# One kernel, three edits: attention products spread over three tiles, an expert tile in another order, and a new opening

## The chip, the cores and the metric

One Trainium2 chip, one of its cores. The metric is the device time of one execution in microseconds (us), as the median of several runs. The profile shows one further execution by the hardware profiler. PE is TensorE (PEld its weight loads), DVE VectorE, ACT ScalarE, POOL GpSimd, SP SyncE, which here only issues DMAs.

## What is computed

```python
# attention: B, H, S, D = 4, 8, 1152, 64
q_pool = q.reshape(B, H, S // 2, 2, D).mean(axis=3)
scores = scale * np.matmul(q_pool, k.transpose(0, 1, 3, 2))
scores = scores - np.max(scores, axis=-1, keepdims=True)
attn = np.exp(scores); attn = attn / (np.sum(attn, axis=-1, keepdims=True) + 1e-09)
x = np.matmul(attn, v)                     # then to (2304, 512)
# feed-forward 512 -> 2048 -> 512 with an ELU
h = x @ w_in
x = np.where(h > 0.0, h, np.exp(np.minimum(h, 0.0)) - 1.0) @ w_out
# eight experts, top one of each token, 512 -> 1024 -> 512 with a ReLU
expert_idx = np.argmax(xn @ en.T / tau, axis=1)
out[mask] = gate_w[mask, None] * (np.maximum(x[mask] @ w1[e], 0.0) @ w2[e])
```

All inputs and outputs are fp32. The kernel keeps that precision by splitting each operand into a high part (rounded to fp32r, the one-pass format of TensorE) and the rest, and adding three products.

## The kernel before

**Attention.** The 32 heads go in 16 pairs. A pair has nine query tiles of 128 rows (`TILES`), s = 0 to 8; tile 4 (`MIX`) holds rows of both heads. In the PE program (`pair`) the work between two tiles forms a slot. Slot s has: the last 128 columns of the scores of tile s (L608, after the exponential of tile s-1 is done), eight transposes of the probabilities of tile s-1 (`transpose_p`, L647), the first 1024 columns of the scores of tile s+1, one round of three transposes that prepares q or k of a coming pair (`transpose_kq`, L595), a ninth transpose, and products of v with transposed probabilities (`product`, L633) into the one bank `out_ps`. The products come in four groups (`GROUPS`) of nine keys each; a key is two matmuls, of 256 columns in groups 0 and 3 and 320 in groups 1 and 2. `AV_FIRST` and `AV_LAST` say in which slot a group does its first five keys and its last four: slot 3 has five keys of group 0, slot 4 four, slot 5 none, slots 6, 7 group 1, slots 8, 0 group 2, slots 1, 2 group 3. The first of each part's keys (`EARLY_KEYS`) goes ahead of the preparing round.

ACT rounds the transposed probabilities (`high`, L423), takes the exponential (L461) and copies the prepared round (L438). DVE subtracts the rounded part (`rest`, L510), takes the maximum of the first 1024 columns of the next tile (`max_own`, L516), joins it with the last 128 (L551), adds a finished group (`add_low`, L526) and inverts the row sums (`invert`, L531 and L533, at the end of slot 1). The inverse is transposed by PE with the last keys of group 0 and copied by DVE (`copy_inv`, L539); SP sends it out and back as a broadcast (`scale_out`), POOL multiplies (`scale`, L285), SP stores. POOL also splits q, k and v of the coming pairs (`split_kq`, L367 to L378, `split_v`, L391, L393). SP is one queue, in the order of its `pair`: `mix`, `load_kq`, `load_v`, `swap`, `scale_out`. Two probability banks `tp` alternate: the second four transposes of a slot wait for the last `rest` of the tile before.

**Opening.** SP loads k, q of pair 0, the expert embedding and tau, k, q of pair 1, then v. DVE splits k and q of pair 0 as a whole, normalises the embedding, splits k and q of pair 1 and v of pair 0. PE transposes nine rounds through two banks, ACT copies each, SP swaps the halves of q into `qTs` by DMA, and only then `main_scores(0, 0, 0)` starts (it waits for nine copies and the swap).

**Feed-forward.** Six groups of 384 tokens; not touched.

**Experts.** The tokens are gathered in tiles of 128 rows by expert. The last group of the feed-forward overlaps with the choice of the experts, and `first_tile` of the experts. `order()` on DVE makes the table of tiles in a chain of small instructions, `columns()` another; `split_xT(1)`, which tile 1 needs, stands behind `order()`, and `split_hT(1, 0)` behind `columns()`. A tile (`tile`) on PE: 12 up matmuls to half 0 of the hidden row (L1684), nine to half 1, four transposes of half 0 (L1676), the last three up matmuls, four transposes of the next tile's rows (L1657), eight down matmuls (L1690), four transposes of half 1, four, eight and four down matmuls. In the first tile of an expert ACT rounds and DVE and POOL subtract the coming expert's weights (L902, L908), in eight chunks.

## Time and profile before

| | |
|---|---|
| three runs, median | 1258.08 us (1256.65 to 1262.06) |
| the profiled execution, its own time | 1258.32 us |
| its span, first to last instruction | 1256.2 us |
| busy: PE, DVE, ACT, POOL | 96%, 70%, 55%, 33% of the span |
| mean granted TensorE clock | 0.996 |
| attention, up to the last product | until 564 us |
| feed-forward, and the choice of the experts | 566 to 988 us |
| expert tiles | 988 to 1251 us |

PE is busy nearly everywhere by the profile, whose matmuls overlap, so its idle time is small and its busy time isn't a lower bound; where a slot takes longer than the same work elsewhere tells more.

### The profile page before, as it was taken

Reading aid. Unit: us, or ns where it says so; the run is one execution under the profiler, and the core shown is the slowest. Engines: PE = TensorE matmul, PEld = TensorE weight load, DVE = VectorE, ACT = ScalarE, POOL = GpSimd, SP = SyncE. Lnnn points to the kernel's source line nnn. Section 1 sums busy time; section 2 is a strip of 40 time slices with the busy share of each in tenths; the row PEclk is TensorE's granted clock in tenths of the full one; section 3 lists DMA queues with packets and bytes.
Section 4 is the critical chain, followed back from the end, with each engine's and each line's share of the span. In section 5 each row is a group of like instructions: output and inputs, shape, how many; then the busy total and the mean of one; then the engine's idle time right before and its main releaser. Section 6 shows DMA issues by size and latency. Waiting matters only on the chain.

```text
span 1256.2 us, 23756 instructions
## 1 busy us (share of the span) xinstructions
PE 1210.0 (96%) x7169; PEld 1062.4 (85%) x7170; DVE 879.6 (70%) x1870; ACT 687.4 (55%) x1349; POOL 412.6 (33%) x321
## 2 busy tenths in 40 slices
PE   5999999999999999989999999999999999999998
PEld 4888888888898888878989898989888777888876
DVE  6888898888888888886465666666596755352264
ACT  4888888888888888774322222222243434242244
POOL 1344444444443432102322222222234233242244
PEclk9999999999999999999999999999999999999999
DMA  7333434444444443135310101010042443333141
GB/s 205 94 94 104 113 106 115 121 112 119 114 121 121 121 121 84 45 112 187 126 51 1 50 0 50 0 50 0 7 159 97 129 156 108 106 104 109 50 151 42
DMA packets 70209, 117.92 MB, mean 94 GB/s; under 512 B 6896, under 2 KB 36736, under 8 KB 70162
## 3 DMA queue, kind: packets, MB, share of 16 engines
q1 hardware_dynamic: 66050, 106.84, 28.5%
q0 software_dynamic: 4112, 10.50, 2.6%
q8 instruction: 24, 0.39, 0.1%
q14 instruction: 23, 0.19, 0.0%
HBM read 79.19 MB, written 15.84 MB: 76 GB/s over the span
## 4 chain that ended last, share of the span: by engine, by line
PE 50%; DVE 2%; DMA 1%; issue 1%; POOL 0%; ACT 0%; SPq 0%; DVEq 0%; POOLq 0%
PE y_ps L1626 16%; PE hid L1611 15%; PE y_ps L1690 9%; PE hid L1684 9%; PE y_ps L1676 1%; PE hid L1657 1%; DMA rs_dram<-inv_rows 0%; POOL g_l L1139 0%; DVE ended L1516 0%; DMA inv_bc<-rs_dram 0%; PE log_ps L1670 0%; DVE wo L134 0%; PE slot_ps L844 0%; PE log_ps L1690 0%; POOL x_out L285 0%
## 5 line engine op out<-in xcount | busy, mean ns | idle before, releaser
L510 DVE TENSOR_TENSOR pT_l<-tp,pT_h 128x512 fp32r<-128x512 f32 (+1 forms) x432 | 229.6, 553 | 58.4 <-ACT pT_h L423 53.6
L423 ACT ACTIVATE pT_h<-tp 128x512 fp32r<-128x512 f32 (+1 forms) x432 | 204.9, 495 | 88.2 <-PE tp L647 84.2
L647 PE MATMUL tp<-ident,prob 128*128 128x128 f32 x1296 | 209.0, 281 | 4.8 <-DVE pT_l L510 2.0
L1139 POOL TENSOR_TENSOR g_l<-g_f,g_h 128x384 fp32r<-128x384 f32 x96 | 103.2, 1075 | 310.0 <-ACT g_h L1197 309.8
L1228 ACT ACTIVATE ex<-hid 128x384 f32<-128x384 f32 x96 | 47.2, 492 | 266.3 <-PE hid L1611 266.3
L1611 PE MATMUL hid<-x_h,wi 128*128 128x384 f32 x672 | 186.9, 339 | 0.0
L1626 PE MATMUL y_ps<-wo,g_h 128*128 128x512 f32 x576 | 180.5, 395 | 2.1 <-POOL g_l L1139 1.3
L461 ACT ACTIVATE prob<-sc,neg_max 128x1152 f32<-128x1152 f32 x144 | 176.1, 1223 | 5.1 <-DVE negated L551 5.1
L516 DVE TENSOR_REDUCE own_max<-sc 128x1 f32<-128x1024 f32 x144 | 175.1, 1216 | 4.0 <-PE sc L608 2.9
L633 PE MATMUL out_ps<-pT_h,v_hl 128*128 128x256 f32 (+1 forms) x576 | 170.4, 313 | 1.2 <-DVE x_raw L526 1.1
L633 PE MATMUL out_ps<-pT_l,v_hl 128*128 128x256 f32 (+1 forms) x576 | 160.2, 295 | 0.0
L647 PEld LDWEIGHTS tp<-ident,prob 128*128 128x128 f32 x1296 | 142.9, 141 | 20.1 <-issue 13.2
L608 PE MATMUL sc<-kT,qT 128*128 128x512 f32 (+1 forms) x384 | 145.3, 378 | 10.2 <-ACT prob L461 9.2
L608 PE MATMUL sc<-kT,qTs 128*128 128x512 f32 (+1 forms) x384 | 137.6, 359 | 0.0
L1611 PEld LDWEIGHTS hid<-x_h,wi 128*128 128x128 f32 x672 | 122.8, 188 | 2.8
L1626 PEld LDWEIGHTS y_ps<-wo,g_h 128*128 128x128 f32 x576 | 105.7, 188 | 22.8 <-POOL g_l L1139 4.0
L633 PEld LDWEIGHTS out_ps<-pT_h,v_hl 128*128 128x128 f32 x576 | 111.7, 194 | 7.2 <-issue 1.6
L1389 DVE TENSOR_SCALAR ex<-ex 128x384 f32<-128x384 f32 x96 | 42.0, 437 | 104.7 <-ACT ex L1228 104.1
L633 PEld LDWEIGHTS out_ps<-pT_l,v_hl 128*128 128x128 f32 x576 | 108.9, 189 | 5.5
L1611 PE MATMUL hid<-x_l,wi 128*128 128x384 f32 x336 | 113.1, 336 | 0.0
L1626 PE MATMUL y_ps<-wo,g_l 128*128 128x512 f32 x288 | 112.2, 390 | 0.0
L1684 PE MATMUL hid<-we_parts,xT_h 128*128 (+1 forms) x336 | 107.6, 402 | 3.7 <-DVE xT_l L1449 2.0
(254 smaller groups left out, 2161.0 us busy)
## 6 DMA issues: line engine op xcount, KB each, us to landing
we_raw<-in_moe_w_dram SPq DMA_DIRECT2D x48, 512.0 KB, 4.1
qTs<-qT SPq DMA_DIRECT2D x32, 320.0 KB, 4.1
stage_k<-in_k_dram SPq DMA_DIRECT2D x16, 576.0 KB, 4.5
stage_q<-in_q_dram SPq DMA_DIRECT2D x16, 576.0 KB, 6.1
v_raw<-in_v_dram SPq DMA_DIRECT2D x16, 576.0 KB, 6.8
k_mix<-kT SPq DMA_DIRECT2D x32, 288.0 KB, 3.3
y_dram<-y_sb SPq DMA_DIRECT2D x7, 768.0 KB, 3.6
inv_bc<-rs_dram SPq DMA_DIRECT2D x32, 144.0 KB, 2.9
```

The lines of the kernel that those rows point to most:

```text
L423: nc.scalar.activation(pT_h[:, j:j + n, at:at + P], bank(odd, r)[:, 0:n * P].rearrange("p (j n) -> p j n", n=P), ACT.Copy).then_inc(high_d ...
L461: nc.scalar.activation(prob[(par + s) % 2][:, :], sc[:, SC_AT[(par + s) % 2]:SC_AT[(par + s) % 2] + S], ACT.Exp, bias=neg_max[:, s:s + 1], ...
L510: nc.vector.tensor_tensor(pT_l[:, j:j + n, at:at + P], bank(odd, r)[:, 0:n * P].rearrange("p (j n) -> p j n", n=P), pT_h[:, j:j + n, at:at ...
L516: nc.vector.tensor_reduce(out, sc[:, first:first + sum(n for col, n in parts)], AX.X, ALU.max, negate=True).then_inc(done, 1)
L608: last = nc.tensor.matmul(out, x, k_part, start=m == 0, stop=m == len(terms) - 1)
L633: last = nc.tensor.matmul(out_ps[:, 0:n], v_hl[par][:, head, j, :], x[:, j, at:at + n], start=j == 0 and m == 0, stop=j == NK - 1 and m == 1)
L647: last = nc.tensor.transpose(bank(buf, r)[:, n * P:(n + 1) * P], prob[buf][:, j * P:(j + 1) * P], ident[:, :])
L1139: nc.gpsimd.tensor_tensor(g_l[:, b, :], g_f[:, b, :], g_h[:, b, :], ALU.subtract).then_inc(g_split, 1)
L1611: last = nc.tensor.matmul(out, w, x[:, k, :], start=m == 0, stop=m == len(terms) - 1)
L1626: last = nc.tensor.matmul(y_ps[t][:, :], x[:, b, cols], w, start=fc == 0 and m == 0, stop=fc == FC - 1 and m == 2)
L1684: last = nc.tensor.matmul(h_ps[n][:, :], x[:, k, :], weights.up(off, low, k, n), start=k == 0 and m == 0, stop=k == DC - 1 and m == 2)
L1690: last = nc.tensor.matmul(o[:, :], x[:, c, :], weights.down(off, low, c), start=c == 0 and x is hT_h and low == 0, stop=c == EC - 1 and x ...
```

## The change

Three parts, which share no line.

1. **Products.** `AV_FIRST` and `AV_LAST` become one table `AV`. Group 0 goes over three slots: keys 0 and 1 in slot 3, 2 to 5 in slot 4, 6 to 8 in slot 5. The other groups stay. `copy_low`, `add_low`, the transpose of the inverse and `copy_inv` follow one slot later. `invert` moves from the end of slot 1 to slot 4 (`INVERT_AT`), behind L551.

2. **Experts.** PE does all up matmuls, then the transposes of half 0, of the next rows and of half 1, then all 24 down matmuls; ACT's ReLUs come together, ahead of the roundings. `split_xT(1)` moves into `order()`, `columns()` is split in two around the `split_hT` of tile 1. The gather of the gates of tile 0 moves behind the gather of tile 1 on POOL. The subtractions of the first two chunks of an expert's weights go ahead of the table entries on DVE.

3. **Opening.** SP loads q of pair 0 first, then k by heads, q and k of pair 1, v. ACT issues the loads of embedding and tau on its own queue, at its start. The first scores stand behind five of ten rounds (rounds 0, 3, 4, 5 and one of swapped q, from `q_turned`), in more banks; the other rounds follow. ACT rounds k of pair 0, DVE splits q of both pairs in three pieces; k of pair 1 and v of pair 0 go to POOL. The embedding is normalised and transposed in the first slots. A small exponential ahead of all loads ACT's table.

```diff
-    AV_FIRST = {3: (0, 0), 6: (1, 0), 8: (2, 0), 1: (3, 1)}
-    AV_LAST = {4: (0, 0), 7: (1, 0), 0: (2, 1), 2: (3, 1)}
+    AV = {3: (0, 0, range(0, 2)), 4: (0, 0, range(2, 6)), 5: (0, 0, range(6, NK)), 6: (1, 0, range(0, 5)), 7: (1, 0, range(5, NK)),
+          8: (2, 0, range(0, 5)), 0: (2, 1, range(5, NK)), 1: (3, 1, range(0, 5)), 2: (3, 1, range(5, NK))}
+    AV_LAST = {s: (g, back) for s, (g, back, keys) in AV.items() if NK - 1 in keys}
+    INVERT_AT = 4
...
+                    if s == INVERT_AT and not start:
+                        invert(i - 1, 1 - par)
...
-                    if s == 1 and not start:
-                        invert(i - 1, 1 - par)
...
+            sp.dma_start(q_raw[0][:, :, :], q_v[0]).then_inc(first_q_loaded[0], 16)
+            for h in range(2):
+                sp.dma_start(k_raw[0][:, h, :], k_v[h]).then_inc(first_k_loaded[h], 16)
+            sp.dma_start(q_raw[1][:, :, :], q_v[1]).then_inc(first_q_loaded[1], 16)
+            sp.dma_start(k_raw[1][:, :, :], k_v[2:4, :, :].rearrange("h p n -> p h n")).then_inc(kq_loaded[1], 16)
             load_v(0, 0)
...
             nc.gpsimd.memset(zero_row, 0.0).then_inc(zeroed, 1)
+            split_second_k(pool, nc.gpsimd)
+            split_v(pool, nc.gpsimd, 0, 0)
             two_pairs(pool, pair)
...
+            act.dma_start(emb, expert_emb[:, :]).then_inc(emb_loaded, 16)
+            act.dma_start(norm[:, 4:5], tau[0:1, 0:1].broadcast_to([E, 1])).then_inc(emb_loaded, 16)
             act.wait_ge(emb_loaded, 32)
             nc.scalar.activation(emb_sq, emb, ACT.Square, accum_out=norm[:, 0:1]).then_inc(squared, 1)
             act.wait_ge(squared, 1)
             nc.scalar.activation(norm[:, 1:2], norm[:, 0:1], ACT.Sqrt).then_inc(rooted, 1)
+            act.wait_ge(rooted, 1)
+            nc.scalar.activation(norm[:, 6:7], norm[:, 1:2], ACT.Exp, scale=-1.0)
+            act.wait_ge(first_summed, 1)
+            nc.scalar.activation(q_turned[:, :, D:2 * D], q_sum[:, 0:ROUND_KQ, :], ACT.Copy, scale=0.5 * D ** -0.5).then_inc(first_high, 1)
+            first_high_k(0)
+            first_copy(0, 0)
+            act.wait_ge(turned, 1)
+            nc.scalar.activation(qTs[0][:, 0:RC], tp[1][:, 0:RC], ACT.Copy).then_inc(turned_copied, 1)
+            for n in (1, 2, 3):
+                first_copy(n, FIRST_ROUNDS[n])
+            first_high_k(1)
+            for n in range(4, 9):
+                first_copy(n, FIRST_ROUNDS[n])
             copy_kq(1, 0, tp[1][:, 0:RC], 1)
...
+            sum_q(0, slice(0, ROUND_KQ), 1).then_inc(first_q_split, 1)
+            dve.wait_ge(first_q_split, 1)
+            V.tensor_copy(q_turned[:, :, 0:D], q_hl[0][:, 0:ROUND_KQ, D:2 * D]).then_inc(first_q_split, 1)
+            split_first_k(0)
+            sum_q(0, slice(ROUND_KQ, TILES), 2).then_inc(first_q_split, 1)
+            dve.wait_ge(first_q_split, 3)
+            dve.wait_ge(first_high, 1)
+            sum_q(1, slice(0, TILES), 3).then_inc(first_q_split, 1)
+            split_first_k(1)
...
             def tile(j, off, s):
                 pe.wait_ge(xT_split, j + 1)
                 up(off, 0, range(DC), s).then_inc(up_ready, 1)
-                up(off, 1, range(DC - 1))
+                up(off, 1, range(DC)).then_inc(up_ready, 1)
                 transpose_h(j, 0)
-                up(off, 1, range(DC - 1, DC)).then_inc(up_ready, 1)
                 transpose_rows(j + 1)
+                transpose_h(j, 1)
                 pe.wait_ge(o_ready, j)
                 down_tile(o_ps, j, off, s)
...
                 link(V.tensor_reduce(table_f[:, FIRST:FIRST + SLOTS + 1], earlier[:, :, :], AX.X, ALU.add))
+                split_xT(1)
...
-                columns()
+                begin_columns()
                 split_hT(1, 0)
+                split_hT(1, 1)
                 split_xT(2)
-                split_hT(1, 1)
+                end_columns()
```

## Rows read from the trace of the kernel before

**Rows 1.** The page: busy us, share of the span and instructions of each engine.

```profile
PE 1210.0 (96%) x7169; PEld 1062.4 (85%) x7170; DVE 879.6 (70%) x1870; ACT 687.4 (55%) x1349; POOL 412.6 (33%) x321
```

**Rows 2.** Stretches (us; PE, PEld, DVE, ACT, POOL busy; clock): slots 3-6, pair, 15 pairs.

```profile
367.61:371.86 4.25, 4.17 (x33) 3.72 (x31) 4.02 (x8) 3.76 (x9) 4.17 (x3) 1.00 0.08 24
371.86:375.34 3.48, 3.48 (x30) 3.26 (x29) 2.56 (x6) 2.54 (x5) 3.32 (x4) 1.00 0.00 0
375.34:378.72 3.38, 2.89 (x22) 2.11 (x19) 3.33 (x9) 3.14 (x8) 2.32 (x1) 1.00 0.01 1
378.72:382.89 4.17, 4.11 (x29) 3.71 (x29) 3.68 (x8) 3.44 (x8) 1.08 (x1) 1.00 0.24 71
357.10:390.31 33.21, 32.58 (x240) 29.55 (x239) 28.78 (x62) 27.73 (x58) 14.14 (x9) 1.00 0.42 114
53.42:555.45 502.03, 489.26 (x3543) 440.53 (x3541) 438.67 (x916) 413.48 (x863) 190.21 (x121) 1.00 0.39 109
```

**Rows 3.** Timeline of PE, same pair: start, duration, instruction, idle before.

```profile
371.14 0.28 PE L633 MATMUL out_ps<-pT_h,v_hl 128*128 128x256 f32 x1
371.26 0.28 PE L633 MATMUL out_ps<-pT_l,v_hl 128*128 128x256 f32 x1
...
376.58 0.47 PE L608 MATMUL sc<-kT,qT 128*128 128x512 f32 x1
...
378.72 0.33 PE L608 MATMUL sc<-kT,qT 128*128 128x128 f32 x1 [0.49 <-ACT prob L461]
...
380.07 0.47 PE L608 MATMUL sc<-kT,qT 128*128 128x512 f32 x1
...
383.88 0.48 PE L608 MATMUL sc<-kT,qT 128*128 128x512 f32 x1
```

**Rows 4.** Timeline of DVE, same pair, slot 4.

```profile
373.44 1.29 DVE L510 TENSOR_TENSOR pT_l<-tp,pT_h 128x512 fp32r<-128x512 f32 x2 [0.73 <-ACT pT_h L423]
```

**Rows 5.** The first instruction of `invert`: its line in all pairs (ns).

```profile
L531 DVE TENSOR_SCALAR row_den<-row_sum x16: 161/416/1456, 63.1 to 560.0; 128x9 f32<-128x9 f32 x16
```

**Rows 6.** Timeline of another pair, DVE and POOL at the end of slot 1.

```profile
464.92 1.44 POOL L367 TENSOR_TENSOR q_sum<-stage_q 128x576 f32<-128x576 f32 x1 [14.62 <-DMA stage_q<-in_q_dram]
464.94 1.46 DVE L531 TENSOR_SCALAR row_den<-row_sum 128x9 f32<-128x9 f32 x1
```

**Rows 7.** Timeline of POOL in the pair of Rows 2.

```profile
369.00 2.71 POOL L373 TENSOR_TENSOR k_hl<-stage_k,k_hl 128x1152 fp32r<-128x1152 f32 x1
```

**Rows 8.** Timeline of the opening.

```profile
6.93 0.76 DVE L367 TENSOR_TENSOR q_sum<-stage_q 128x576 f32<-128x576 f32 x1 [4.71 <-DMA stage_q<-in_q_dram]
7.05 0.63 ACT L475 ACTIVATE prob<-prob 8x512 f32<-8x512 f32 x1 [4.93 <-DMA emb_norm<-in_moe_tau_dram]
...
9.09 0.20 ACT L477 ACTIVATE emb_norm<-emb_norm 8x1 f32<-8x1 f32 x1
...
22.81 1.22 ACT L461 ACTIVATE prob<-sc,neg_max 128x1152 f32<-128x1152 f32 x1 [3.50 <-DVE negated L551]
```

**Rows 9.** Timeline of PE, expert tile 1.

```profile
996.68 0.73 PE L1684 MATMUL hid<-we_parts,xT_h 128*128 128x512 f32 x2 [1.99 <-DVE xT_l L1449]
...
1008.52 1.20 PE L1690 MATMUL y_ps<-we_parts,hT_l 128*128 128x512 f32 x4 [1.30 <-DVE hT_l L1454]
```

**Rows 10.** A stretch of expert tile 1, columns as in Rows 2.

```profile
997.60:1001.20 3.60, 3.60 (x11) 2.84 (x10) 3.23 (x12) 2.17 (x4) 1.57 (x2) 0.55 0.31 74
```

**Rows 11.** Timeline of DVE in `columns()`, tile 1.

```profile
1003.12 3.23 DVE L1516 TENSOR_TENSOR ended<-begun,most 1x256 f32<-1x256 f32 x1
```

**Rows 12.** Timeline of PE, two further expert tiles.

```profile
1082.04 2.10 PE L1690 MATMUL y_ps<-we_parts,hT_h 128*128 x8
...
1092.22 0.61 PE L1684 MATMUL hid<-we_parts,xT_h 128*128 x2
...
1093.26 0.72 PE L1684 MATMUL hid<-we_parts,xT_h 128*128 x2
...
1094.40 2.10 PE L1690 MATMUL y_ps<-we_parts,hT_h 128*128 x8
```

More of the change, by code:

```diff
@@ L325, in pair @@
                 if not last:
-                    sp.wait_ge(kq_split, i + 1)
+                    if first and par == 0:
+                        sp.wait_ge(first_q_split, 3)
+                        sp.wait_ge(first_k_split, 2)
+                    else:
+                        if first:
+                            sp.wait_ge(first_q_split, 4)
+                        sp.wait_ge(kq_split, i)
                     load_kq(i + 2, par)
@@ L586, in transpose_kq @@
             def transpose_kq(i, par, u, out):
-                if u == 0:
-                    pe.wait_ge(kq_split, i + 1)
+                if isinstance(i, int) and i < 1:
+                    if u < 3:
+                        pe.wait_ge(first_q_split, 1 if u == 0 else 3)
+                    else:
+                        pe.wait_ge(first_k_split, (u - 3) // 3 + 1)
+                elif isinstance(i, int) and i < 2:
+                    if u == 0:
+                        pe.wait_ge(first_q_split, 4)
+                    if u == 3:
+                        pe.wait_ge(kq_split, 1)
+                elif u == 0:
+                    pe.wait_ge(kq_split, i)
                 for n in range(ROUND_KQ):
@@ L630, in product @@
                         pe.wait_ge(o_added, G)
+                    else:
+                        pe.wait_ge(emb_copied, 1)
                 for j in keys:
@@ L650, in multiply @@
             def multiply(i, par, s, start, T, part):
-                if s in AV_FIRST and not (start and s < 3):
-                    g, back = AV_FIRST[s]
-                    if g == 0:
+                if not (start and s < 3):
+                    g, back, keys = AV[s]
+                    if g == 0 and 0 in keys[part]:
                         pe.wait_ge(v_split, i + 1)
-                    product(4 * (i - back) + g, g, (par + back) % 2, KEYS_A[part], T - 2)
-                if s in AV_LAST and not (start and s < 3):
-                    g, back = AV_LAST[s]
-                    product(4 * (i - back) + g, g, (par + back) % 2, KEYS_B[part], None, i - 1 if g == 0 and not start else None)
+                    product(4 * (i - back) + g, g, (par + back) % 2, keys[part], T - 2, i - 1 if g == 0 and not start else None)
             def pair(i, par, first, last):
@@ L678, in pair @@
                     multiply(i, par, s, start, T, slice(0, EARLY_KEYS))
+                    if start and s == 1:
+                        transpose_emb()
                     if before:
@@ L1039, in most_entry, with all_tiles @@
             return eng.value_load(most_rows[0:1, n:n + 1], min_val=0, max_val=high)
-        def all_tiles(eng, tile, last_tile):
+        def all_tiles(eng, tile, last_tile, begin=lambda off, s: None):
             eng.wait_ge(table_ready, 1)
@@ L1295, in _ @@
             root(GT * KNOWN, 2 * GT)
+            relu(0, 1)
             round_hT(0, 0)
-            relu(0, 1)
             round_hT(0, 1)
             round_xT(1)
+            round_w = lambda chunks: [weights.round(act, 1, weights.size, c) for c in chunks]
+            round_w(range(0, 2))
             gate_exponent(2 * GT, 2)
-            tile(1, 0, 0)
+            relu(1, 0)
+            round_w(range(2, 3))
+            relu(1, 1)
+            round_hT(1, 0)
+            round_hT(1, 1)
+            round_xT(2)
+            round_w(range(3, weights.CHUNKS))
             all_tiles(act, tile, last_tile)
@@ L1538, in tile, with begin @@
                 split_w(weights.DVE_CHUNKS[5:])
+            def begin(off, s):
+                for c in weights.DVE_CHUNKS[0:2]:
+                    weights.subtract(dve, V, s + 1, weights.size - off, c)
             def last_tile(j, off, s):
@@ L1585, in _ @@
             order()
-            split_xT(1)
             next_ids(2, col + 2)
@@ L1664, in transpose_y, with logits @@
                 last.then_inc(yT_ready, 1)
-            def logits():
-                for t in range(GT):
+            def logits(tiles):
+                for t in tiles:
                     pe.wait_ge(yT_copied[t], 1)
@@ L1705, in down_tile @@
             def down_tile(o, j, off, split=None):
-                down_high(o, j, off, 0, split)
-                transpose_h(j, 1)
-                down_low(o, j, off, 0)
-                down_high(o, j, off, 1, split)
-                down_low(o, j, off, 1).then_inc(down_ready, 1)
+                for n in range(HALVES):
+                    down_high(o, j, off, n, split)
+                    last = down_low(o, j, off, n)
+                last.then_inc(down_ready, 1)
             def first_tile():
@@ L1748, in last_tile @@
                 up(off, 0, range(DC), s).then_inc(up_ready, 1)
[L1749 removed]
+                up(off, 1, range(DC)).then_inc(up_ready, 1)
                 transpose_h(j, 0)
[L1751 removed]
+                transpose_h(j, 1)
                 pe.wait_ge(o_ready, j)
```

203 lines of the change are left out of this document (132 added, 71 removed).

## The prediction

> **What bounds the kernel now.** I read the page first: PE is busy for 1210 us of a span of 1256.2 [rows 1]. That leaves at most 46 us of plain idle time, so a gain must come from slots in which PE's work is stretched, or from the ends. Three timelines show where that is.
>
> First the attention, by stretches. One pair of heads takes 33.21 us and fifteen pairs take 502.03, or 33.47 each [rows 2]. The slots differ: 4.25 us in slot 3, which has five keys of products and the three-term scores of the mixed tile, 3.48 in slot 4, 3.38 in slot 5, which has no products at all, 4.17 in slot 6 [rows 2]. A key costs two matmuls; their starts stand 0.12 us apart (371.26 less 371.14 [rows 3]; 256 columns at 2.4 GHz are 0.107), and I take 0.237 us a key of group 0. Slot 5 saves three or four such keys against its neighbours and yet is no shorter: something else limits it. Two limits can be read off.
>
> The ACT limit: from the end of the eight transposes (376.58, where the next scores start) to the next slot (378.72) pass 2.14 us, and PE idles 0.49 of them for the exponential [rows 3]. The DVE limit: the transposes of a slot wait for the last `rest` of the tile before. They ended 4.72 us after the start of the slot before (376.58 less 371.86), and again 4.73 (380.07 less 375.34); where nothing holds them they end 0.99 after their own slot's start (383.88 less 382.89) [rows 2, 3]. So a slot has E = the later of (own start + 0.99) and (start of the slot before + 4.72), and its end is E plus its work, or E + 2.14 if that is later. The same walk gives the old pair as 33.2, as measured.
>
> Second, the opening: the first exponential starts at 22.81 [rows 8]. Third, expert tile 1: PE idles 1.99 and 1.30 us for two subtractions of DVE that stand behind chains of small instructions [rows 9]. The other tiles have a period of 12.36 us (1094.40 less 1082.04) with no idle time shown [rows 12].
>
> **Part 1, products.** Slot 3 loses three keys: 4.25 - 0.71 = 3.54. Slot 4 keeps four but loses the inverse's transpose (0.14 as an estimate, one 128-column transpose with its load): 3.34. Its successor's transposes are then held until 3.34 + 1.38 = 4.72 after its start, so slot 5 is 1.38 + its work (1.35 without products, three keys 0.71, the inverse 0.14): 3.58. Slot 6 was held for 1.35 instead of 0.99 [rows 2, 3]; with a slot before it of 3.58 it is held for 1.14 at most, so 3.95 or less; the walk gives 3.89. Sum 14.35 against 15.28 [rows 2]: **0.93 us a pair, 14.9 us** for 16. Bounds: 0.7 a pair (11) if the hold grows by 0.1 in two slots, 1.2 (19) if there is no hold at all and slot 5 takes 3.2. The copies and additions of group 0 move to slot 6 with the work that hid them in slot 5; group 1's first key comes some 2.1 us into slot 6, after that addition at about 1.6, so this wait stays covered by 0.5 us.
>
> SP's queue is the one passed: `scale_out` ends one slot, about 3.4 us, later, and `mix`, `load_kq` and `load_v` of the next pair stand behind it. I find `mix` about 1 us later against the slots than now, and its data are wanted four slots on. Cost nothing; if that cover were gone, 1 us a pair.
>
> `invert` moves. Its first instruction takes 0.161 us at best, 1.456 at worst, 0.416 in the median [rows 5]. In the long case it started 0.02 us after a subtraction of POOL and ended 0.04 after it [rows 6]: it waits for POOL's whole instruction. In slot 1 that happened in about half of the pairs, and the pairs average 0.26 us over the clean one [rows 2]: **4.0 us** over fifteen, which the move gives back. But in slot 4 POOL is busy 3.32 of 3.48 us [rows 2], so now nearly every pair collides. DVE has 0.73 us idle there [rows 4], and the two instructions need about 0.4 of it. With `mix` 1 us later and slots 3 and 4 starting as worked out, I place `invert` near the end of the subtraction that took 2.71 [rows 7], with 0.8 us of it left: 0.8 + 0.3 - 0.73 = about 0.35 us a pair, **5.3 us lost**. Bounds: nothing (POOL between two instructions) and 2.2 us a pair (POOL just begun), 33 us. Part 1 together: 14.9 + 4.0 - 5.3 = **13.6**.
>
> The Trainium skill has the rule for this on its page SBUF — State Buffer, section Who interferes with whom: a DVE instruction in a 2-port mode or with two inputs in SBUF blocks fully against one of GpSimd that reads SBUF, and whichever starts first holds the ports to its end. By this rule, the trace agrees: 1.46 us for an instruction of 0.16, ended with POOL's.
>
> **Part 2, experts.** The chain of tile 1: its first up matmuls start at 996.68 [rows 9]. Half 1's transposes now come ahead of the down matmuls, so `order()` starts some 2 us sooner, the next rows are transposed four matmuls earlier (0.9), and `split_xT(1)` no longer waits for the chain's tail (about 0.6). I expect the start about 2.1 earlier, and 1.3 from the second wait [rows 9], which goes as `split_hT(1, 0)` no longer stands behind the instruction of 3.23 us [rows 11]. About 1 us after the idle 1.99 us the granted clock is 0.55 for 3.60 us [rows 9, 10], nearly the 1.2 GHz level instead of 2.4: 3.60 x 0.45 = 1.6 us more than at full clock. With only a short wait left I expect full clock here. Sum 2.1 + 1.3 + 1.6 = **5.0**; bounds 2 (one of the three fails to come) and 7. Each further tile: three switches from transposes to matmuls become one (two matmuls take 0.72 after transposes, 0.61 otherwise [rows 12]), 0.2 to 0.3 gained; half 1's transposes must now wait for its ReLU (0.2) and the down matmuls for the rounding behind it (0.1). Net 0, within 0.1 a tile, 2 us over nineteen.
>
> **Part 3, opening.** Free of other waits: q lands about 5.2, as the two loads landed at 6.93 [rows 8] and half the bytes are gone. The embedding, on a queue of its own, should land at 4.5 (bounds 3.5 and 7.05, the present time [rows 8]). ACT then needs 2.24 us to the end of the square root (7.05 to 9.29 [rows 8]) and, for the exponential's table, an estimated 1.5 more: 8.25. Rounding, split, transposes and copies of half of k take about 3.8, so the scores start at 12 and end at 14.1. Behind them ACT copies six more rounds, some 0.45 each and 0.6 until the first can start, ahead of the first exponential in its program. That one so starts at 17.4 instead of 22.81 [rows 8]: 5.4 gained. Against this, POOL now splits k of pair 1 and v of pair 0 from about 10.4: two subtractions of 2.71 [rows 7] and two roundings, put at half, about 8 us in all, while DVE still has four to six instructions with inputs in SBUF. Each waits for one of POOL's as in [rows 6]. If they take turns throughout, DVE's last one (`split_first_k(1)`, on which rounds 6 to 8 wait, and behind them the first exponential) ends at about 20.8 and the exponential starts at 23.4, 0.6 later than now. Between 17.4 and 23.4, I take 21.3, nearer to turns, as the row shows whole waits: **1.5 gained**, bounds -1 and +5.4.
>
> [...]
>
> **Sum.** 13.6 + 5.0 + 1.5 = 20.1. The profiled execution took 1258.3 on its own time (the median is 1258.1): **1238**.
>
> **The rivals.** A measurement of this kernel tells 0.5% (6.3 us) from no change.
> (a) The forecast, all three with partial collisions: 1238, own range 1231 to 1245. Chance 0.6.
> (b) No collisions: POOL's phase in slot 4 leaves `invert` free, and the opening gets its whole 5.4: 14.9 + 4.0 + 5.0 + 5.4 = 29, 1229. For it: half of the pairs were clean before; against it: POOL's 3.32 of 3.48. Chance 0.18.
> (c) Slots 3 to 5 are all held by the DVE loop at 3.6 to 3.8: the keys fill idle time but shorten little, 3 us instead of 14.9; total 3 + 4.0 - 5.3 + 5.0 + 1.5 = 8: 1250. For it: slots with quite different work take about the same; against it: PE is busy 4.17 of 4.25 us in slot 3 [rows 2], so its keys are on the path. Chance 0.12.
> (d) The other side: `invert` meets the beginning of POOL's 2.71 us in every pair: 2.2 us lost in fifteen pairs, 33, and 14.9 + 4.0 + 5.0 + 1.5 - 33 = -7.6: 1266. It decides from 25.4 / 15 = 1.7 us a pair. Against it: my phase would have to be 1.5 us off in all of them. Chance 0.04.
> (e) Experts slower: each of the nineteen further tiles waits 0.4 us more for the rounding of half 0, 8 us: 1238 + 8 = 1246. Chance 0.06.
>
> The range that holds 8 in 10 leaves (d), most of (c) and the lower half of (b) out: 1228 to 1249. Faster by over 0.5%: (a), (b), (e) and two thirds of (c), 0.92; the same: the rest of (c) and a milder (d), 0.05; slower 0.03.
>
> **What would show it.** After: slots of a pair near 3.5, 3.3, 3.6, 3.9, the pair near 32.6 with collisions and 32.3 without; L531 (now in slot 4) with a median near 1 us; in slot 5 hardly any wait of PE for the exponential; tile 1 without the 1.99 and 1.30 and no slow matmuls; tiles of 12.3 to 12.4; the first exponential near 21. I am wrong if the pair stays above 33, if L531 takes over 2 us in most pairs, or if the tiles pass 12.6.

## The result, and the profile after

The changed kernel takes **1251.5 us** (median of 5 runs, 1250.4 to 1253.7) against 1258.1: a ratio of 0.9945 (95% interval 0.9926 to 0.9964), 6.6 us less. The forecast was 1238, its range 1228 to 1249. The sign was right, a third of the gain came, and the time fell outside the range.

The page after: busy time of each engine, to be read against [rows 1].

```profile
PE 1206.2 (97%) x7172; PEld 1064.8 (85%) x7173; DVE 870.2 (70%) x1868; ACT 687.3 (55%) x1354; POOL 421.6 (34%) x325
```

PE is 3.8 us less busy and the span 6.5 shorter (1249.7 against 1256.2). The time is found by laying the two timelines beside each other at six marks: the first exponential, the last exponential of the attention, the first down product of the feed-forward, the first up product of the experts, and the up products of tiles 1 and 2.

| stretch | before | after | gained | forecast |
|---|---|---|---|---|
| start to first exponential | 22.81 | 24.08 | -1.27 | +1.5 |
| first to last exponential | 532.64 | 525.08 | +7.56 | +13.6 |
| last exponential to first down product of the feed-forward (the seam) | 19.05 | 24.20 | **-5.15** | 0 |
| to the experts' first up product | 402.23 | 401.78 | +0.45 | 0 |
| to tile 1's first up product | 19.95 | 18.67 | +1.28 | +2.1 |
| tile 1's up to tile 2's up | 15.63 | 12.59 | +3.04 | +2.9 |
| to the end of the span | 243.89 | 243.30 | +0.59 | 0 |

The last three rows, the experts, gave 4.9 of a forecast 5.0, but not by the forecast's parts: 0.8 is missing in the first and 0.6 came in the last, where nothing was forecast. The first three rows, in which the forecast was off by more, are taken in turn, with the lines that show them.

**The slots.** Slots 3 to 6 of an undisturbed pair after, columns as in [rows 2] (length, busy PE, PEld, DVE, ACT, POOL, clock, DMA):

```profile
298.60:302.16 3.56, 3.48 (x27) 3.00 (x25) 3.42 (x8) 3.10 (x7) 3.39 (x3) 1.00 0.30 72
302.16:306.02 3.86, 3.60 (x30) 3.21 (x28) 3.69 (x9) 3.28 (x7) 3.78 (x4) 1.00 0.00 0
306.02:309.33 3.31, 3.31 (x27) 2.83 (x25) 2.76 (x7) 2.78 (x7) 3.23 (x2) 1.00 0.00 0
309.33:313.50 4.17, 4.10 (x30) 3.71 (x29) 4.17 (x10) 3.83 (x9) 0.45 (x1) 1.00 0.00 1
```

14.90 us against 15.28 [rows 2] and a forecast 14.35. Slots 5 and 6 together take 7.48, forecast 7.47; slots 3 and 4 take 7.42, forecast 6.88. So the miss sits in slot 4. Another undisturbed pair of the changed kernel, what PE, ACT and DVE do from slot 3's scores of the mixed tile to the end of slot 4's transposes (slot 3 starts at 165.91, slot 4 at 169.49):

```profile
165.91 0.22 PE L708 MATMUL sc<-kT,qT 128*128 128x128 f32 x1
...
167.17 0.71 PE L708 MATMUL sc<-kT,q_own 128*128 128x512 f32 x2
167.72 0.40 PE L708 MATMUL sc<-k_mix,q_rest 128*128 128x512 f32 x1
167.96 0.63 PE L708 MATMUL sc<-kT,q_own 128*128 128x512 f32 x2
168.43 0.40 PE L708 MATMUL sc<-k_mix,q_rest 128*128 128x512 f32 x1
168.67 0.28 PE L745 MATMUL out_ps<-pT_h,v_hl 128*128 128x256 f32 x1
...
168.90 0.38 PE L695 MATMUL tp<-ident_r,k_hl 128*128 128x128 f32 x3
...
170.66 0.63 PE L759 MATMUL tp<-ident,prob 128*128 128x128 f32 x4 [0.26 <-DVE pT_l L597]
171.04 0.48 PE L708 MATMUL sc<-kT,qT 128*128 128x512 f32 x1
```

```profile
169.53 0.49 ACT L477 ACTIVATE kT<-tp 128x384 fp32r<-128x384 f32 x1 [0.28 <-PE tp L759]
169.92 0.27 ACT L459 ACTIVATE pT_h<-tp 128x128 fp32r<-128x128 f32 x1
```

```profile
170.22 0.29 DVE L597 TENSOR_TENSOR pT_l<-tp,pT_h 128x128 fp32r<-128x128 f32 x1
```

The mixed tile's scores are six matmuls where another tile has four. Behind them stand one key, the transposes of k, ACT's copy of these (which idled 0.28 us for PE), ACT's rounding of the ninth block, DVE's `rest` of it, and then slot 4's second half of transposes, which idles 0.26. They end at 171.04, **5.13 us** after the start of slot 3, not 4.72 as in [rows 2, 3]. In the kernel before, slot 3 was itself 4.25 long [rows 2], and 4.25 + 0.99 is 5.24: a hold of 5.13 could not have been seen in it.

**`invert` in slot 4.** Its line after, ns least, median, most, answering to [rows 5]:

```profile
L618 DVE TENSOR_SCALAR row_den<-row_sum x16: 161/610/1396, 70.9 to 553.7; 128x9 f32<-128x9 f32 x16
```

One of the long ones, and the instruction of POOL beside it:

```profile
203.52 1.40 DVE L618 TENSOR_SCALAR row_den<-row_sum 128x9 f32<-128x9 f32 x1
```

```profile
202.20 2.69 POOL L399 TENSOR_TENSOR k_hl<-stage_k,k_hl 128x1152 fp32r<-128x1152 f32 x1
```

It ends at 204.92 and POOL's at 204.89. In all thirteen pairs in which it takes more than 0.17 us it ends 0.02 to 0.04 us after an instruction of POOL. The median rose from 0.416 to 0.610, and the interval of two exponentials around it, 3.48 when undisturbed, was 3.5 to 4.34 in nine of the fifteen pairs. Added up, pairs 1 to 14 stand 3.9 us above fourteen undisturbed ones, where before they stood 4.5 above.

**The opening.** DVE and POOL in the opening after:

```profile
10.82 1.50 DVE L560 TENSOR_TENSOR q_sum<-stage_q 128x384 f32<-128x384 f32 x1
12.35 2.73 DVE L562 TENSOR_SCALAR q_hl<-q_sum 128x384 fp32r<-128x384 f32 x1
15.12 1.38 DVE L564 SCALAR_TENSOR_TENSOR q_hl<-q_sum,q_hl 128x384 fp32r<-128x384 f32 x1
16.53 3.06 DVE L560 TENSOR_TENSOR q_sum<-stage_q 128x576 f32<-128x576 f32 x1
19.62 0.75 DVE L562 TENSOR_SCALAR q_hl<-q_sum 128x576 fp32r<-128x576 f32 x1
```

```profile
10.51 1.40 POOL L410 CAST k_hl<-stage_k 128x1152 fp32r<-128x1152 f32 x1 [8.38 <-DMA stage_k<-in_k_dram]
11.99 2.87 POOL L412 TENSOR_TENSOR k_hl<-stage_k,k_hl 128x1152 fp32r<-128x1152 f32 x1
14.81 1.27 POOL L425 CAST v_hl<-v_raw 128x1152 fp32r<-128x1152 f32 x1
16.16 2.81 POOL L427 TENSOR_TENSOR v_hl<-v_raw,v_hl 128x1152 fp32r<-128x1152 f32 x1
```

Each of DVE's first four instructions here ends 0.2 to 0.6 us after one of POOL's, a little less than it takes by itself. L560 on 576 elements takes 3.06 us, on 384 it takes 1.50, and L562 on 384 takes 2.73; L562 on 576, when POOL is done, takes 0.75. The two engines took turns until POOL had finished, and ACT's first exponential came at 24.08.

**The seam, which the forecast did not have.** Before, then after: SP's load of x for the feed-forward, ACT's rounding of it, and PE's first feed-forward product.

```profile
552.63 0.49 SPq L92 DMA_DIRECT2D x_f<-xT_dram  x1
```

```profile
561.93 1.48 ACT L96 ACTIVATE x_h<-x_f 128x1536 fp32r<-128x1536 f32 x1
```

```profile
566.32 0.42 PE L1611 MATMUL hid<-x_h,wi_first_h 128*128 128x384 f32 x1 [2.09 <-PEq L189]
```

```profile
550.24 0.55 SPq L92 DMA_DIRECT2D x_f<-xT_dram  x1
```

```profile
559.66 1.48 ACT L96 ACTIVATE x_h<-x_f 128x1536 fp32r<-128x1536 f32 x1 [3.91 <-DMA x_f<-xT_dram]
```

```profile
564.06 0.66 PE L1749 MATMUL hid<-x_h,wi_first_h 128*128 128x384 f32 x1 [6.10 <-PEq L191]
```

The last exponential stands at 555.45 and at 549.16. So the load was issued 2.82 us ahead of it before, and is issued 1.08 behind it after: 3.9 us later in the attention's own time. The cause is in the first part of the change. The last key of group 0 now falls into slot 5, so the inverse's transpose does too, and `copy_inv` runs a slot later; on it hang, one after the other, the store of the row, its broadcast, POOL's `scale` and the store of its result. The load does not need that result: it brings the first 384 tokens, whose rows were stored pairs ago. But it stands behind all of this in SP's queue, and behind 2 MB of weights, which go the same way. It takes 9.4 us to land, where the median of the six such loads of the kernel is 4.8. ScalarE waits 3.91 us for the load, PE stands 6.10 us where it stood 2.09, and the clock that is granted afterwards is low for longer in this trace. The stretch from PE's first feed-forward product to the first down product, after and before:

```profile
564.06:573.36 9.30, 9.22 (x36) 8.93 (x37) 5.60 (x8) 5.43 (x8) 1.02 (x1) 0.68 0.68 226
```

```profile
566.32:574.50 8.18, 8.11 (x36) 7.81 (x37) 5.51 (x8) 5.42 (x8) 1.03 (x1) 0.79 0.63 216
```

0.68 for 9.30 us against 0.79 for 8.18, in both a part at 1.2 and the rest at 2.4 GHz: another 1.1 us.

### The profile page after: what moved, and what is told of

Same layout as the page of the kernel before. It is cut to its first block, busy times and chain, and to the rows that moved or that the text cites. A ratio compares the mean times of both kernels' runs of the same rounds, so it can differ in the third digit from the quotient of the medians.

```text
span 1249.7 us, 23779 instructions
## 1 busy us (share of the span) xinstructions
PE 1206.2 (97%) x7172; PEld 1064.8 (85%) x7173; DVE 870.2 (70%) x1868; ACT 687.3 (55%) x1354; POOL 421.6 (34%) x325
## 4 chain that ended last, share of the span: by engine, by line
PE 51%; DVE 2%; issue 1%; DMA 0%; ACT 0%; POOL 0%; DVEq 0%; POOLq 0%
PE hid L1749 16%; PE y_ps L1764 16%; PE y_ps L1829 8%; PE hid L1823 8%; PE y_ps L1815 1%; PE hid L1795 1%; DVE we_parts L1029 1%; DMA x_rows<-y_dram,in_ids 0%; PE log_ps L1808 0%; DVE hT_l L1585 0%; DVE o_sb L1605 0%; PE slot_ps L965 0%; DVEq L1157 0%; POOL g_l L1263 0%; DVE ended L1651 0%
## 5 line engine op out<-in xcount | busy, mean ns | idle before, releaser
L759 PE MATMUL tp<-ident,prob 128*128 128x128 f32 x1296 | 212.1, 281 | 8.7 <-DVE pT_l L597 5.2
L745 PE MATMUL out_ps<-pT_h,v_hl 128*128 128x256 f32 (+1 forms) x576 | 172.9, 315 | 1.2 <-DVE x_raw L613 1.1
L1823 PE MATMUL hid<-we_parts,xT_h 128*128 (+1 forms) x336 | 104.0, 391 | 0.5 <-DVE xT_l L1580 0.5
```

The source lines that it names most:

```text
L745: last = nc.tensor.matmul(out_ps[:, 0:n], v_hl[par][:, head, j, :], x[:, j, at:at + n], start=j == 0 and m == 0, stop=j == NK - 1 and m == 1)
L759: last = nc.tensor.transpose(bank(buf, r)[:, n * P:(n + 1) * P], prob[buf][:, j * P:(j + 1) * P], ident[:, :])
L1823: last = nc.tensor.matmul(h_ps[n][:, :], x[:, k, :], weights.up(off, low, k, n), start=k == 0 and m == 0, stop=k == DC - 1 and m == 2)
```

## The experiments

Four causes were put to the test, each on the changed kernel with one edit or two: the seam, the collisions of `invert`, the mixed tile's chain, and the turns in the opening. Two more runs put a part on the kernel before. Ratios below are to the kernel before, run on the same chip at the same time. Those runs of it had medians of 1259.3 to 1260.7, so I compare ratios, and give a difference between two kernels as the difference of ratios times 1258; of two intervals that is good to about 3 us. Stretches of the traces are exact to 0.1. This table has for each kernel the first exponential, the time from first to last, and the seam, all us:

| kernel | ratio (interval) | first exp. | attention | seam |
|---|---|---|---|---|
| before | 1 | 22.81 | 532.64 | 19.05 |
| changed | 0.9945 (0.9926 to 0.9964) | 24.08 | 525.08 | 24.20 |
| a_weights_ahead | 0.9884 (0.9868 to 0.9901) | 24.02 | 527.17 | **18.55** |
| b_weights_ahead | 1.0001 (0.9990 to 1.0012) | 22.55 | 531.56 | 19.08 |
| a_x_ahead | 0.9887 (0.9870 to 0.9903) | 24.11 | 523.01 | **19.06** |
| a_invert_slot0 | 0.9906 (0.9892 to 0.9921) | 23.80 | **521.02** | 23.82 |
| a_mixed_key_later | 0.9911 (0.9897 to 0.9925) | 24.10 | 522.49 | 22.67 |
| a_pool_held | 0.9878 (0.9860 to 0.9897) | **17.77** | 521.52 | 22.51 |
| b_experts | 0.9953 (0.9936 to 0.9970) | 22.69 | 533.47 | 19.19 |
| a_keys_5_4_0 | 0.9925 (0.9904 to 0.9946) | 23.84 | 527.17 | 20.44 |
| a_mixed_two_terms | 0.9886 (0.9865 to 0.9907) | 24.13 | 519.89 | 21.90 |
| a_three | 0.9850 (0.9830 to 0.9870) | 23.82 | 517.98 | 17.97 |
| a_all4 | **0.9806** (0.9789 to 0.9823) | 18.09 | 517.48 | 17.95 |
| a_all4_keys_2_3_4 | 0.9797 (0.9775 to 0.9818) | 17.79 | 517.38 | 19.08 |

### The seam

**a_weights_ahead.** In SP's program for the last pair, on the changed kernel:

```diff
+                if last and par:
+                    sp.wait_ge(kq_split, PAIRS - 1)
+                    for c in range(2):
+                        loads.load_w(sp, c)
                 if not (first and par == 0):
                     scale_out(sp, i - 1)
...
-            for c in range(2):
-                loads.load_w(sp, c)
             sp.wait_ge(x_stored, 16 * H // 2)
             loads.load_x(sp, 0)
```

> The changed kernel with one edit on SyncE: the first four weight chunks of the feed-forward are loaded in the last pair ahead of the scaling of pair 14, not behind it. The theory that the seam lost time (the row of inverses is copied 3.5 us later against the end of attention, so the load of x_f is issued 1.09 us after the last exponential, behind 2 MB of weights, and ScalarE waits 3.91 us for it) expects x_f issued 2 us sooner and landed some 4 us sooner still, the 6.10 us gap before the first feed-forward product down to 2 to 3 us, less of the 1.2 GHz restart behind it, and 1246 to 1248 us in all (3.5 to 5.5 faster than the changed kernel). The rival, that the gap is the change of program blocks and not the transfer, expects no change of the gap and 1251 us.

Measured: 0.9884, which is 7.7 us below the changed kernel's ratio (some 3 of it lie within the two intervals). PE's first feed-forward product and the stretch from it to the first down product:

```profile
562.66 0.41 PE L1750 MATMUL hid<-x_h,wi_first_h 128*128 128x384 f32 x1 [1.35 <-PEq L191]
```

```profile
562.66:569.74 7.08, 6.58 (x36) 6.29 (x37) 5.41 (x8) 5.54 (x8) 1.01 (x1) 1.00 0.60 199
```

The gap is 1.35 us in place of 6.10, ACT takes x with no wait, and the clock is at its full level from the first product, so that the stretch is 7.08 long instead of 9.30. The seam goes from 24.20 to 18.55, 5.65 us, just above the 3.5 to 5.5 that the theory expected. The traced execution was the slowest of its four (1249.3 against a median of 1245.2), with an attention 2.1 us longer than the changed kernel's, so the trace shows the 5.65 of the seam and not the 7.7 of the ratio. The rival (a change of blocks) is out.

**b_weights_ahead.** The same edit on the kernel before.

> The kernel before with the same edit on SyncE. The seam theory expects nothing of it, within 0.5 us: there x_f landed while ScalarE still had other work, its copy x_h ran with no wait at 561.93, and the gap of 2.09 us was the work on the spot. Should it gain 3 us or more here as well, the later row of inverses is not what the changed kernel lost by, and the seam was open in both.

Measured: 1.0001, seam 19.08 against 19.05, PE's gap 2.08. There the transfer was hidden and the edit is worth nothing. Together the two runs say that the changed kernel had made a new wait, not found an old one.

**a_x_ahead.** The changed kernel with the load of x, and not the weights, ahead of the scaling:

```diff
+                if last and par:
+                    sp.wait_ge(emb_stored, 16)
+                    sp.wait_ge(x_stored, 16 * H // 2)
+                    loads.load_x(sp, 0)
                 if not (first and par == 0):
                     scale_out(sp, i - 1)
...
-            sp.wait_ge(x_stored, 16 * H // 2)
-            loads.load_x(sp, 0)
```

> The changed kernel with one edit on SyncE: the load of x for the first 384 tokens, whose rows have long been stored, goes ahead of the scaling of pair 14 in the last pair; the four weight chunks stay behind it. The load only stood behind the scaling in SyncE's queue. The theory that the seam waits for this one transfer expects ScalarE to take x with no wait, the gap before the first feed-forward product at 1.4 to 2.1 us in place of 6.10, and the seam (last exponential to first down product) at 18.5 to 19.1 in place of 24.20: 5 us, a ratio near 0.989. The rival, that the weight chunks issued at the same late time are what binds, expects ScalarE to wait for the chunk of w_in instead, a gap of 4 us or more and a seam over 22.

Measured: 0.9887, 7.3 us below the changed kernel by ratio. PE's first feed-forward product:

```profile
558.00 0.41 PE L1751 MATMUL hid<-x_h,wi_first_h 128*128 128x384 f32 x1 [2.09 <-PEq L191]
```

The gap is 2.09, to the hundredth that of before, and the seam 19.06 against 19.05. This one transfer, by its place in the queue, was the whole loss of the seam. The other 2.1 us between the two traces' attentions are not the edit's: the collisions of `invert` and the first pair were cheaper in this run.

**a_keys_5_4_0.** Group 0 back to slots 3 and 4, `invert` in slot 0:

```diff
-    AV = {3: (0, 0, range(0, 2)), 4: (0, 0, range(2, 6)), 5: (0, 0, range(6, NK)),
+    AV = {3: (0, 0, range(0, 5)), 4: (0, 0, range(5, NK)), 5: (0, 0, range(0, 0)),
-    INVERT_AT = 4
+    INVERT_AT = 0
```

> The changed kernel with the old split of the product of group 0 (five keys in slot 3, four in slot 4, none in slot 5), so that the inverse is transposed in slot 4 and its row copied in slot 6 again; the denominators' instructions stand in slot 0, as in the run with that edit alone (1246.8), which is what this one is set against. The theory that the split over three slots wins 0.38 us a pair and costs the seam its time expects undisturbed pairs of 33.2 us (6 us lost over sixteen), x_f landed before ScalarE asks for it, a gap of 2.1 us before the feed-forward in place of 5.67 with its slow restart (4 to 5 won), and 1248 to 1249 us. If the seam's loss came from something else, the gap stays and 1252.5 to 1253 us come out.

Measured: 0.9925, 2.4 us over a_invert_slot0 by ratio. The attention takes 527.17, 6.15 more, with undisturbed pairs of 33.2, as expected. The seam takes 20.44 in place of 23.82: 3.4 us won, not the 4 to 5 of the expectation. The load of x is issued 2.66 us ahead of the last exponential, as in the kernel before, and yet lands so that ACT waits 1.24 us: it was 10.5 us under way (548.35 issued, taken up at 558.85), where before it took 9.3 at most. So the slot of `copy_inv` explains 3.4 of the 4.8 us of the seam's loss in this run; why the transfer was longer stays open.

### The collisions of `invert`

**a_invert_slot0.** `INVERT_AT = 0` alone.

> The changed kernel with the denominators' two instructions of VectorE moved from slot 4 to slot 0 of the next pair, where GpSimd has nothing to do. The theory that the instruction with 9 elements waits out GpSimd's work expects each of its 15 rows near 0.17 us (they are 0.16 to 1.40 now), the intervals from exponential to exponential of slot 5 at 3.48 in all pairs instead of 3.46 to 4.34, and 3 to 5 us off the changed kernel (1247 to 1248.5). The rival, that the long row only stands for a wait that another instruction would show in its place, expects the intervals as they are and 1251 us.

Measured: 0.9906, 4.9 us below the changed kernel; attention 4.06 shorter. The line of `invert`:

```profile
L618 DVE TENSOR_SCALAR row_den<-row_sum x16: 161/169/170, 55.5 to 549.4; 128x9 f32<-128x9 f32 x16
```

Its most is 0.170 us where it was 1.396, all intervals around slot 5 are 3.48, and all fifteen pairs lie between 32.71 and 32.95. Together with the ends that fall on those of POOL's instructions, this shows POOL's work as the whole cause. The rival is out.

### The mixed tile

**a_mixed_key_later.** In PE's pair:

```diff
-                    multiply(i, par, s, start, T, slice(0, EARLY_KEYS))
+                    early = 0 if s == MIX - 1 else EARLY_KEYS
+                    multiply(i, par, s, start, T, slice(0, early))
...
-                    multiply(i, par, s, start, T, slice(EARLY_KEYS, None))
+                    multiply(i, par, s, start, T, slice(early, None))
```

> The changed kernel with the one key of the product that TensorE takes ahead of the transposes of k moved behind them, in slot 3 alone. The theory that slot 4 is held by the mixed tile's chain (six score products in place of four, then the key, the transposes of k, ScalarE's copy, its rounding of the last part, VectorE's rest of it, TensorE) expects the second half of slot 4's transposes 0.2 us sooner after the start of slot 3, an undisturbed pair of 32.6 us in place of 32.83, and some 3 us less in all (1248). The rival, that VectorE's own queue (sum of the low part, two rests, the maximum) holds it, expects 32.83 and 1251 us.

Measured: 0.9911, 4.3 us below the changed kernel by ratio; the undisturbed pair takes 32.60 (32.83), and slot 4's transposes end 4.90 us after the start of slot 3. 0.23 us a pair came back, the two matmuls of one key, by putting them behind three transposes. VectorE's queue was not touched, so it was not the limit.

**a_mixed_two_terms.** `+ [(q_rest[:, :], k_mix[:, col:col + n])]` is left out of the mixed tile's terms.

> The changed kernel without the third score product of the mixed tile (the part of q against k that mixes the two heads is left out; three matmuls of some 0.24 us a pair). The theory that slot 4 is held by the mixed tile's chain expects the second half of slot 4's transposes to end 4.72 us after the start of slot 3, as in the other slots, in place of 5.13, slots 3 and 4 together 6.9 to 7.0 us in place of 7.44, pairs of 32.3 to 32.4 us and 1243 to 1244 us in all. The rival, VectorE's queue in slot 3, expects 5.13 to stay, at most 0.1 us a pair from the shorter scores, and 1250 us.

Measured: 0.9886, 7.4 us below the changed kernel. PE at the start of slot 3 and at the end of slot 4's transposes:

```profile
295.89 0.23 PE L708 MATMUL sc<-kT,qT 128*128 128x128 f32 x1
...
300.64 0.48 PE L708 MATMUL sc<-kT,qT 128*128 128x512 f32 x1
```

4.75 us in place of 5.13, slots 3 and 4 together 7.06 in place of 7.42, and the undisturbed pair 32.45: with the third term gone, the hold that the forecast had used for every slot holds here too. The forecast's 32.3 was 0.15 too low even so, and the forecast's own rule would account for it: with slot 3 at 3.54, a hold of 4.72 keeps slot 4's transposes until 1.18 after its start, 0.19 later than where nothing holds them. The forecast gave slot 4 3.34 us without this. With it slots 3 and 4 come to 7.07; measured 7.06.

**a_all4_keys_2_3_4.** On a_all4 (below), `4: range(2, 5), 5: range(5, NK)`.

> The four edits of the last run (1234.4) and the keys of group 0 as 2, 3 and 4 in place of 2, 4 and 3. In the changed kernel slot 4 ends 2.31 us after its transposes with four keys, 0.17 more than the 2.14 of a slot that only waits for its exponential, and slot 5 (3.3 us) has room. The theory of holds expects slot 4 at 3.46 to 3.5, slots 5 and 6 together still 7.5, pairs of 32.45 us, 2.3 us in all: 1232. If the keys are plain work that only moves, slot 5 grows by what slot 4 loses and slot 6 stays: 1234.4.

Measured: 0.9797 with an interval of 0.9775 to 0.9818, no different from a_all4's 0.9806; attention 517.38 against 517.48. A miss, and it tells something. Slot 4 did become 3.47 long (294.30 less 290.83 on PE), but the exponentials of the mixed tile and of the next two kept their distances:

```profile
292.94 1.22 ACT L502 ACTIVATE prob<-sc,neg_max 128x1152 f32<-128x1152 f32 x1
...
296.43 1.22 ACT L502 ACTIVATE prob<-sc,neg_max 128x1152 f32<-128x1152 f32 x1
...
299.90 1.22 ACT L502 ACTIVATE prob<-sc,neg_max 128x1152 f32<-128x1152 f32 x1
```

3.49 and 3.47, as ever. Slots 4 to 6 take 3.47, 3.67 and 3.98, together 11.12, where they take 3.63, 3.32 and 4.16, together 11.11, in a_all4. Here the pace was that of one exponential to the next, and where PE's slot ended inside it was of no account; what sets the 3.48 was not tested. The rival of that expectation was right in the time, though not in the slots: slot 5 grew by more than slot 4 lost, and slot 6 did not stay.

### The opening

**a_pool_held.** In POOL's program:

```diff
+            pool.wait_ge(first_k_split, 2)
             split_second_k(pool, nc.gpsimd)
             split_v(pool, nc.gpsimd, 0, 0)
```

> The changed kernel with one wait more: GpSimd begins the split of the second k and of the first v when VectorE has done its share of the first k, not beside it. The theory that the two engines take turns in the opening (VectorE's sum of 384 columns took 1.50 us, its scaling 2.73, its sum of 576 columns 3.06, where an undisturbed one of 576 takes 0.75 to 0.76) expects these rows at 0.5 to 0.76 us, the first exponential at 17 to 18.5 instead of 24.08, and 1245 to 1246.5 us in all. The rival, that the first exponential waits for a transfer or for ScalarE's two table loads, expects it at 22 or later and 1250 to 1251 us. A second rival: GpSimd's work is only moved into the first slots, where the wait for the second k gives half of it back (1248).

Measured: 0.9878, 8.4 us below the changed kernel. The same lines of DVE:

```profile
10.56 0.55 DVE L561 TENSOR_TENSOR q_sum<-stage_q 128x384 f32<-128x384 f32 x1
11.15 0.36 DVE L563 TENSOR_SCALAR q_hl<-q_sum 128x384 fp32r<-128x384 f32 x1
12.14 0.76 DVE L561 TENSOR_TENSOR q_sum<-stage_q 128x576 f32<-128x576 f32 x1
...
17.11 2.29 DVE L579 TENSOR_SCALAR x_f<-x_f,emb_norm 8x512 f32<-8x512 f32 x1
```

1.50, 2.73 and 3.06 us became 0.55, 0.36 and 0.76, and the first exponential stands at 17.77, 6.3 us sooner. Only one instruction pays, the scaling of the embedding at 17.11, 2.29 us in place of 0.53, and it lies beside other work: slot 0 is 3.28 long. Both rivals are out. The turns were the whole loss, and one wait more took them away. The attention was 3.6 us shorter as well: 0.9 in that slot 0 (4.17 in the changed kernel), and the rest because pairs 1 to 14 stand only 1.0 us above undisturbed ones, which is not shown to be the edit's own.

### The experts alone

**b_experts.** The kernel before with part 2 of the change.

> The kernel before with the expert stage of the change alone (order of the tiles' work on all four engines, the gather of the second tile's rows ahead of the gates). The forecast's 5.0 us, of which the two traces show 5.0 between the first expert product and the end (279.5 against 274.5), expects 1254 us here, and the second tile's last down products without the 1.30 us wait and without the stretch at 0.55 of the clock. The rival, that the clock's recovery came with the new alignment after the attention and not with the order of the tiles, expects the start of the second tile 1 to 2 us sooner and no more, 1256.5 to 1257.5.

Measured: 0.9953, 5.9 us below the kernel before. The first product of tile 1 and the clock around it, against [rows 9, 10]:

```profile
998.24 0.73 PE L1702 MATMUL hid<-we_parts,xT_h 128*128 128x512 f32 x2 [0.55 <-DVE xT_l L1459]
```

```profile
994.00:1002.00 8.00, 6.80 (x31) 5.05 (x30) 5.69 (x32) 4.41 (x7) 1.49 (x2) 1.00 0.18 40
```

One wait of 0.55 us instead of 1.99, and 1.00 of the clock where it was 0.55 for 3.60 us. From tile 1's up to tile 2's up it takes 12.5 us in place of 15.63, with the attention untouched, and 12.5 to 12.6 in every other trace with the new order; this part is the order's. But the lower clock came all the same, ahead of tile 1:

```profile
983.40:986.80 3.40, 3.40 (x15) 2.49 (x14) 1.17 (x7) 1.24 (x3) 0.00 (x0) 0.50 0.95 245
```

From the experts' first up product to tile 1's it takes 20.57 us here, 0.6 more than before, not 1 to 2 less, so from that first product to the end this trace shows 2.7 us, not 5. (It is the slowest of the five executions behind the ratio, 1256.2 against a median of 1253.2.) The twelve traces with the new order fall into two kinds in this stretch: six take 18.5 to 18.7 us at 1.00 of the clock, six take 20.1 to 20.6 with such a piece at 0.50 in it. The changed kernel's 18.67 was of the first kind. What decides between them is not shown, so the theory is borne out in the ratio and behind tile 1, and the rival is not out for the stretch ahead of it.

### Together

**a_three** has the first three edits, without the hold in the opening.

> The changed kernel with three edits together: weight chunks ahead of the scaling, the denominators in slot 0, the mixed tile's early key behind the transposes of k. If the three causes are separate, the gains add up: seam 5.5, collisions 3.5 to 4, mixed tile 3 to 3.5, so 1238.5 to 1239.5 us, with undisturbed pairs of 32.6 us throughout. If the seam only moves with the attention's end (less to win once nothing before it is late), 1241 to 1242.

Measured: 0.9850, some 1239.2 us on the scale of 1258.1. Attention 517.98 (7.10 less than the changed kernel; the two causes measured alone are 4.06 and 16 x 0.23 = 3.7), seam 17.97, pairs of 32.6 throughout.

**a_all4** adds the hold.

> The same three edits and GpSimd held back in the opening. If the opening's turn-taking is a cause of its own, another 5 to 6.5 us: 1232.5 to 1234. If the second rival of the opening is right, 1236 to 1237; if it was a transfer or the table loads, 1239.

Measured: 1234.4 us, 0.9806 (0.9789 to 0.9823): 24 us below the kernel before and 17 below the changed one. The first exponential stands at 18.09 (23.82 in a_three), and nothing of that is given back later. It is the fastest version here, level with a_all4_keys_2_3_4.

## Why the prediction was wrong

The forecast was 20.1 us, the trace shows 6.5. By its own terms:

- **Products, 14.9 us: 6.1 came.** This is the largest error. The step that failed is "the start of the slot before + 4.72", taken for every slot from two rows in which the tile ahead was an ordinary one. Behind the mixed tile it is 5.13, and the sum of slots 3 and 4 was 7.42 in place of 6.88. Two things in that chain were shown one at a time: taking one key out of it gave 0.23 us a pair, leaving out the third score term gave 0.38; they were not measured together. The other part of the miss is in "Slot 4 keeps four but loses the inverse's transpose": its 3.34 leaves out the hold that the rule itself puts on slot 4, 0.19 us. With it the rule gives 3.54, 3.53, 3.39 and 4.15, together 14.61 or 10.7 us for 16 pairs, so of the 0.54 by which slots 3 and 4 were off, 0.19 is this and 0.35 the mixed tile. Rival (c), slots held by the loop, was put at 0.12 and had the nearer total, 1250; that is luck, as its 3 us for the products were too low, its slots 3 to 5 of 3.6 to 3.8 were 3.56, 3.86 and 3.31, and it had no seam.
- **`invert`, 4.0 back and 5.3 lost: 4.5 back and 3.9 lost**, and 0.8 more in the first pair. The mechanism and the place were right; the median of the line was 0.61 where I said near 1.
- **Opening, +1.5: it was -1.27.** It came 0.3 below the lower bound of -1. Both cases had been worked out nearly right: full turns as an exponential at 23.4 (it came at 24.08; ACT took up the embedding at 5.54 in place of 4.5, which may be a part of this), no turns as 17.4 (17.77 with POOL held). I took a middle between two cases, though the rows showed whole instructions waited out and none that did half of it. The Trainium skill (SBUF — State Buffer, Who interferes with whom) has it that whichever engine starts first holds the ports to its end. By that rule every instruction of DVE that starts beside one of POOL's waits it out, and the trace agrees: all four beside POOL's four did, 1.38 to 3.06 us each, and the next one, with POOL done, took 0.75.
- **Experts, 5.0: 4.9 came**, as 1.28 for 2.1, 3.04 for 2.9 and 0.59 for 0. The middle term, read off rows with a wait and a clock in them, is sound: it came in every trace with the new order. The close total is in part luck: two misses cancel, and the 1.28 hangs on a trace without the piece at 0.50 of the clock, which half of the traces with the new order have.
- **The seam, not in the sum: -5.15.** I had the right link ("`scale_out` ends one slot, about 3.4 us, later") and followed it only to the next pair, where four slots of cover made it free. At the end of the attention there is no next pair: what stands behind `scale_out` there is the weights and the load of x, and before the change x landed with nothing to spare. The step that failed is "Cost nothing".

What stays open is why x took 10.5 us to land in a_keys_5_4_0, what sets the 3.48 us from one exponential to the next, and in which executions the lower clock falls into the experts' first stretch.

## What to carry to other kernels

When a step in a loop moves later, follow it out of the loop's last turn as well as into the next: the cover inside is not the cover at the end. A hold that is read where nothing else is longer holds only for rows of that kind; look which slot has other work in its chain, and count from one exponential (or whatever is the pace) to the next, not between the ends of one engine's slots. And where two engines take turns in whole instructions, the middle between turns and no turns is no forecast: take one of the two.

## What was not expected of the hardware

A DVE instruction of 0.16 us took 2.34 us in one pair of a_weights_ahead (and 2.30 in another), and the pair was 1.8 us longer; 1.46 was the most in the kernel before [rows 6], where it stood beside POOL's shorter instructions. How often `invert` collides varies from kernel to kernel (3.9 us over fourteen pairs in the changed one, 1.0 in a_pool_held, with the same slots), so a part of the difference between any two such kernels is this and not their edit; with `invert` in slot 0 it was gone. And over the feed-forward's first products the granted clock was 0.68 behind a gap of 6.10 us in the changed kernel, 0.79 behind 2.09 in the kernel before, and 1.00 behind 1.35 in a_weights_ahead, so there a gap was paid for twice. But the length of the gap does not decide it: the clock was 0.81 over the same work behind 5.69 in a_pool_held, and 1.00 behind 2.09 and 2.08 in a_three and a_all4, whose gap was as long as that of the kernel before. In a_weights_ahead the lower clock came too, but ahead of the gap (0.57 from 556.80 to 560.80, over the attention's last work). Where it falls changes the seam by over 1 us from one kernel to the next: 17.95 in a_all4 at 1.00 over those products, 19.08 in a_all4_keys_2_3_4 at 0.79, with a gap of 2.08 in both.
